# First expert tile in two halves of 256 tokens, round 1 key scores ahead, and another order on VectorE

### What does this kernel compute?

```python
# q, k, v: (4, 8, 768, 48), beta: (4, 8, 768)
k_n = k / (np.linalg.norm(k, axis=-1, keepdims=True) + 1e-06)
for t in range(768):
    y[:, :, t] = einsum('bhd,bhde->bhe', q[:, :, t], state)
    v_old = einsum('bhde,bhd->bhe', state, k_n[:, :, t])
    state = state + beta[t] * einsum('bhd,bhe->bhde', k_n[:, :, t], v[:, :, t] - v_old)
x = y.transpose(0, 2, 1, 3).reshape(3072, 384)
g = np.maximum(x @ w_in, 0.0) ** 2                       # 384 -> 2048
x = g @ w_out                                            # 2048 -> 384
h = np.maximum(np.maximum(x @ w1, x @ w2), x @ w3)       # 384 -> 768, three times
out = h @ w_out2                                         # 768 -> 384
```

### What does the change do?

Tile 0 is computed as 32 blocks of 256 tokens in place of 16 of 512: first the tokens of step 0, then those of step 1, with each weight block loaded once for each half. P follows H by three blocks there. The tile's first half is loaded after Y(0), its second after Y(1), and the list puts Q, R, V, Y and S of step 1 among the first 19 entries of H and P, where they stood ahead of all of them. K(2) and K(3) stand ahead of X(0), in four banks of their own, from which VectorE gathers straight. ScalarE empties both parts of T(0). GpSimd makes the low half of w_out in 16 parts, each after the H of its block. In VectorE's order the steps of round 1's norm and inversion start earlier, an evacuation may come up to 1.0 us (by the model) ahead of the matmuls' end in place of another step of the inversion, and "root" of a later round moves back to behind the round's first step. The diff, cut to its core:

```diff
--- before.py
+++ after.py
@@ -44,8 +44,9 @@
         four = ctx.enter_context(nc.psum_tensor("att", [P, 4, 512], F32))
         att = [four[:, i, :] for i in range(3)]
-        hid = [four[:, 3, :], ctx.enter_context(nc.psum_tensor("hid", [P, 512], F32))[:, :]]
-        acc = [ctx.enter_context(nc.psum_tensor(f"acc{i}", [P, 512], F32)) for i in range(3)]
+        next_four = ctx.enter_context(nc.psum_tensor("acc", [P, 4, 512], F32))
+        hid = [four[:, 3, :], next_four[:, 0, :]]
+        acc = [next_four[:, 1 + i, :] for i in range(3)]
         x_hi = sb("x_hi", [P, KM, TT_], F32R)
         x_lo = sb("x_lo", [P, KM, TT_], F32R)
...
@@ -177,25 +178,58 @@
...
+        HALF_T = TT_ // 2
+        N0 = 2 * NF
+        def step0(t):
+            return NF * (t + 1) if t else 0
+        def tile_of(i):
+            return max(i // NF - 1, 0)
+        def cols_of(i):
+            return slice(HALF_T * (i // NF), HALF_T * (i // NF + 1)) if i < N0 else slice(0, TT_)
+        def in_bank(bank, i):
+            return bank[:, 0:HALF_T] if i < N0 else bank[:, :]
+        def slot(buf, i):
+            return buf[:, i % 4 // 2, HALF_T * (i % 2):HALF_T * (i % 2 + 1)] if i < N0 else buf[:, i % 2, :]
+        def users(i):
+            return max(i - 3, 0) if i < N0 else i - 1
+        def at_once(i):
+            return i < N0 or i % NF < 2
+        def two_on(i):
+            return i >= N0 and i % NF + 2 < NF
         def chain(r):
             more = r + 1 < NR
             if r:
                 out = [("X", r), ("T", r)]
-                out += [("K", 2 * r + 2), ("K", 2 * r + 3), ("root", r + 1)] if more else []
+                out += [("K", 2 * r + 2), ("K", 2 * r + 3)] if more else []
                 if r == 1:
                     out[1], out[2] = out[2], out[1]
                 for s in (2 * r, 2 * r + 1):
                     out += [("R", s), ("V", s), ("Q", s)] if s % 2 == 0 else [("Q", s), ("R", s), ("V", s)]
                     out += [("Y", s), ("S", s)]
-                return out
-            return [("X", 0), ("lo", 0), ("lo", 1), ("lo", 2), ("T", 0), ("mask", 0), ("K", 2), ("V", 0), ("K", 3), ("Y", 0),
-                    ("S", 0), ("Q", 1), ("R", 1), ("V", 1), ("root", 1), ("Y", 1), ("norm", 1), ("S", 1)]
+                return out[:-8] + [("root", r + 1)] * more + out[-8:]
+            return [("X", 0), ("lo", 0), ("lo", 1), ("lo", 2), ("T", 0), ("V", 0), ("root", 1), ("Y", 0), ("S", 0)]
+        def chain_end():
+            return [("Q", 1), ("R", 1), ("V", 1), ("Y", 1), ("S", 1)]
         def feed(t):
-            out = []
-            for f in range(NF + 2):
-                out += [("H", NF * t + f)] if f < NF else []
-                out += [("P", NF * t + f - 2)] if f >= 2 else []
+            out, n, lag = [], NF if t else N0, 2 if t else 3
+            for f in range(n + lag):
+                out += [("H", step0(t) + f)] if f < n else []
+                out += [("P", step0(t) + f - lag)] if f >= lag else []
             return out
         ON_PE = ("K", "X", "T", "Q", "R", "V", "S", "Y")
@@ -213,12 +247,18 @@
                     at += 1
             return out + work[at:]
-        plan = [("K", 0), ("K", 1), ("root", 0), ("norm", 0), ("Q", 0)] + chain(0) + [("x", 0)]
+        EARLY, SWITCH = 0, 19
+        plan = [("K", 0), ("K", 1), ("root", 0), ("norm", 0), ("K", 2), ("Q", 0), ("K", 3)] + chain(0)
+        plan += [("part", f) for f in range(EARLY)] + [("x", 0)]
         for t in range(NR):
             steps = feed(t)
-            if t + 1 < NR:
-                begin, end = (10, 27) if t == 0 else (2, 27)
-                steps = merged(steps, chain(t + 1), begin, end) + [("x", t + 1)]
+            if t == 0:
+                first, rest = steps[:SWITCH], steps[SWITCH:]
+                steps = merged(first, chain_end(), 2, 17) + merged(rest, chain(1), 0, len(rest) - 9) + [("x", 1)]
+                for f in range(EARLY, NF):
+                    steps.insert(steps.index(("H", f - EARLY)) + 1, ("part", f))
+            elif t + 1 < NR:
+                steps = merged(steps, chain(t + 1), 4 if t == 1 else 2, 27) + [("x", t + 1)]
             if t + 1 == NR:
...
-        KA = [("K", 0)] + [w for w in plan if w[0] in "KQ" and w[1] >= 2]
+        KA = [("K", 0)] + [w for w in plan if w[0] in "KQ" and w[1] >= 2 and w != ("K", 3)]
         KA_AT = {w: n for n, w in enumerate(KA)}
-        BANKS, BEFORE = {}, {}
-        ring = [w for w in plan if w[0] in ON_PE and w not in (("K", 0), ("K", 1), ("Q", 0), ("K", 2), ("K", 3), ("S", 0), ("S", 1))]
+        BANKS, BEFORE, last_in = {}, {}, {}
+        BANKS["K", 0], BANKS["K", 1] = (0, 1), (2, 3)
+        BANKS["K", 2], BANKS["K", 3] = (4, 5), (6, 7)
+        for point in ("X", "T", "V", "Y"):
+            BANKS[point, 0] = (0, 1)
+        BANKS["Q", 0] = BANKS["S", 0] = (2, 3)
+        ring = [w for w in plan if w[0] in ON_PE and w not in BANKS]
         for i, w in enumerate(ring):
-            BANKS[w] = (att[2 * i % 3], att[(2 * i + 1) % 3])
-            BEFORE[w] = (ring[i - 2] if i >= 2 else None, ring[i - 1] if i >= 1 else None)
-        BANKS["K", 2] = BANKS["K", 3] = (acc[0], acc[1])
-        BANKS["Q", 0] = (hid[1], acc[2])
-        BANKS["S", 0] = BANKS["S", 1] = (hid[0], hid[1])
-        BANKS["K", 0], BANKS["K", 1] = (att[0], att[1]), (att[2], hid[0])
+            BANKS[w] = (2 * i % 3, (2 * i + 1) % 3)
+        for w in [w for w in plan if w[0] in ON_PE]:
+            BEFORE[w] = tuple(last_in.get(b) for b in BANKS[w])
+            for half, b in enumerate(BANKS[w]):
...
+            us = {"K": 1.3, "X": 2.3, "T": 2.3, "Q": 1.4, "R": 1.3, "V": 1.3, "S": 1.8, "Y": 2.1, "H": 2.05, "P": 2.05}
+            on_ve = {"norm": 2.2, "X": 1.2, "T": 1.2, "Q": 1.4, "R": 1.1, "S": 1.1, "Y": 1.4, "weights2": 2.3, "split": 1.8}
+            out, todo, pe, ve, opening = [], [], 4.0, 4.0, True
...
+                if w == ("x", 0):
+                    pe, opening = max(pe, 70.5), False
                 if what == "root":
                     flush(i, ("gather", 2))
-                    todo += [("norm", i, 0, 2.2)] * (i > 1) + inverse_work(i)
-                    free["norm" if i > 1 else "inv", i, 0] = max(pe, ve) + 1.0
+                    todo += [("norm", i, 0, 2.2)] * (i > 0) + inverse_work(i)
+                    free["norm" if i > 0 else "inv", i, 0] = max(pe, ve) + 1.0
                 elif what == "K" and i % 2 == 1:
                     todo += [("gather", i // 2, b, 1.9) for b in range(3)]
                     free["gather", i // 2, 0] = pe + 1.6
                 if what in on_ve:
                     if what in us:
-                        fill(pe)
+                        fill(pe - (0.0 if opening else 1.0))
                     ve = max(ve, pe) + on_ve[what]
-                    if w not in (("R", 0), ("Q", 0)):
+                    if w not in (("R", 0), ("Q", 0), ("T", 0)):
                         out.append((what, i, 0))
...
@@ -316,7 +365,7 @@
         def emptied(what, n, half):
-            return {"K": [(kk_set, 2 * n + half + 1)], "X": [(x0_set, 2 * n + half + 1), (x1_set, 2 * n + half + 1)],
...
                             sp.dma_start(dst[(e + g) % 2][:, :, at + P * g:at + P * g + P],
                                          src[rows, g].bitcast(F32).rearrange("d (n b) t -> d n (b t)", b=NB)
-                                         ).then_inc(st_y if s > 1 else st_y0_hi[g], 16)
+                                         ).then_inc(st_y if s > 1 else first[g], 16)
             def x_first(j):
                 for g in range(NG):
                     sp.wait_ge(st_y0_hi[g], N_ST // 4 * (j + 1))
                     cols = slice(P * (NG * j + g), P * (NG * j + g + 1))
-                    sp.dma_start(x_hi[:, :, cols].bitcast(F32), xh_v[:, :, cols]).then_inc(ld_x0, 16)
+                    sp.dma_start(x_hi[:, :, cols].bitcast(F32), xh_v[:, :, cols]).then_inc(ld_x0[j], 16)
+                    if j:
+                        sp.wait_ge(st_y0_lo[g], N_ST // 4 * (j + 1))
+                        sp.dma_start(x_lo[:, :, cols].bitcast(F32), xl_v[:, :, cols]).then_inc(ld_x0[j], 16)
             def x_load(t):
...
+            sp.wait_ge(kq_p, 4)
+            transposed(kb, k_t, 3, ld_kb)
             for what, i in plan:
                 if (what, i) in KA_AT and 1 <= KA_AT[what, i] < len(KA) - 1:
                     ka_load(KA_AT[what, i] + 1)
-                if what == "Q" and i == 0:
+                if what == "K" and i == 3:
+                    sp.wait_ge(kk_p, 16)
                     kb_load(1)
-                elif what == "Q" and i + 1 < NS:
+                elif what == "Q" and 0 < i and i + 1 < NS:
...
@@ -488,18 +544,19 @@
                 src, raw, hi, lo = pieces[n]
                 pool.wait_ge(w_hi_set, n + 1)
                 for part in range(W_PARTS):
-                    if n < KM:
-                        at = slice(FF // W_PARTS * part, FF // W_PARTS * (part + 1))
```

(167 more changed lines are left out.)

48 lines of the change are left out of this document (18 added, 30 removed).

### What does the profiler show before the change?

How to read it: one execution, slowest core, us unless ns; L and a number is a source line. 1 busy time by engine, 2 the same in 40 slices (tenths; PEclk the granted TensorE clock), 3 DMA queues, 4 the chain that set the end, 5 groups by cost and what they waited for, 6 DMA issues and landing times.

```text
span 909.9 us, 22364 instructions
## 1 busy us (share of the span) xinstructions
PE 848.4 (93%) x9952; PEld 710.3 (78%) x9952; DVE 433.0 (48%) x604; ACT 318.2 (35%) x522; POOL 182.1 (20%) x143
## 2 busy tenths in 40 slices
PE   3275999999999999999999999999999999999998
PEld 3274877787778777877888887888888888888887
DVE  6966979827961697169711112213232233323332
ACT  3321543354335433543454346642121211212111
POOL 1192322132223122223222314420000000000000
PEclk7565999999999999999999999999999999999999
DMA  9446015513451244125412137012020202010011
GB/s 291 149 121 172 16 55 150 167 44 89 115 155 39 80 132 138 56 79 132 137 59 75 42 121 262 1 31 74 1 70 1 70 1 70 1 30 6 3 34 35
DMA packets 51664, 75.11 MB, mean 83 GB/s; under 512 B 5616, under 2 KB 33136, under 8 KB 51184
## 3 DMA queue, kind: packets, MB, share of 16 engines
q1 hardware_dynamic: 48224, 72.01, 26.8%
q10 hardware_dynamic: 3344, 1.67, 0.7%
HBM read 54.79 MB, written 18.87 MB: 81 GB/s over the span
## 4 chain that ended last, share of the span: by engine, by line
PE 85%; DVE 8%; issue 2%; DMA 2%; ACT 1%; POOL 1%; SPq 0%; ACTq 0%; POOLq 0%; DVEq 0%
PE att L990 46%; PE acc L990 26%; PE hid L990 12%; DVE gb L735 2%; POOL act_lo L502 1%; DMA w_raw<-in_w 1%; DVE bv L895 1%; DMA qb<-in_k_t 1%; ACT act_hi L523 0%; DVE gb L733 0%; DVE gb L768 0%; DMA ka<-in_k_t 0%; ACT am L523 0%; DVE rw L843 0%; DVE rw L832 0%
## 5 line engine op out<-in xcount | busy, mean ns | idle before, releaser
L502 POOL TENSOR_TENSOR act_lo<-act,act_hi 128x512 fp32r<-128x512 f32 x96 | 131.8, 1374 | 386.0 <-ACT act_hi L523 386.0
L523 ACT ACTIVATE act_hi<-act 128x512 fp32r<-128x512 f32 x126 | 79.5, 631 | 222.2 <-DVE act L976 118.5
L976 DVE TENSOR_TENSOR act<-att,act 128x512 f32<-128x512 f32 x72 | 49.8, 692 | 177.9 <-PE att L990 177.9
L990 PE MATMUL acc<-act_hi,w_out_hi 128*128 128x512 f32 x288 | 117.2, 407 | 1.5 <-POOL act_lo L502 0.8
L990 PE MATMUL acc<-act_lo,w_out_hi 128*128 128x512 f32 x288 | 112.5, 391 | 0.0
L990 PE MATMUL acc<-act_hi,w_out_lo 128*128 128x512 f32 x288 | 112.5, 391 | 0.0
L990 PEld LDWEIGHTS acc<-act_hi,w_out_hi 128*128 128x128 f32 x288 | 54.0, 187 | 16.7 <-POOL act_lo L502 4.5
L990 PE MATMUL att<-x_hi,w_in_hi 128*128 128x512 f32 x144 | 58.8, 408 | 6.9 <-DMA x_lo<-x_lo_scratch 6.9
L990 PE MATMUL att<-x_hi,w_lo 128*128 128x512 f32 x162 | 63.3, 391 | 0.0
L990 PE MATMUL att<-x_lo,w_hi 128*128 128x512 f32 x162 | 63.3, 391 | 0.0
L990 PE MATMUL att<-w_in_hi,w_lo 128*128 128x512 f32 x162 | 63.3, 391 | 0.0
(11 more groups left out here) (141 smaller groups left out, 1505.9 us busy)
## 6 DMA issues: line engine op xcount, KB each, us to landing
kb<-in_k_t SPq DMA_DIRECT2D x24, 192.0 KB, 3.5
qb<-in_q_t SPq DMA_DIRECT2D x24, 192.0 KB, 3.4
bv<-in_v_tok SPq DMA_DIRECT2D x12, 384.0 KB, 3.1
kn<-in_k_tok SPq DMA_DIRECT2D x12, 384.0 KB, 3.4
x_hi_scratch<-y_hi SPq DMA_DIRECT2D x48, 96.0 KB, 2.7
x_scratch<-x_out SPq DMA_DIRECT2D x6, 768.0 KB, 3.6
out<-x_out SPq DMA_DIRECT2D x47, 96.0 KB, 2.2
ka<-in_k_t SPq DMA_DIRECT2D x22, 192.0 KB, 3.4
```

The source lines that it names most:

```text
L502: nc.gpsimd.tensor_tensor(act_lo[:, i % 2, :], act[:, i % 2, :], act_hi[:, i % 2, :].bitcast(F32), ALU.subtract).then_inc(gl_set, 1)
L523: return nc.scalar.activation(dst, src, ACT.Copy, scale=scale)
L976: nc.vector.tensor_tensor(a, hid2[(3 * i + j) % 4][:, :], a, ALU.max).then_inc(max_set, 1)
L990: return nc.tensor.matmul(dst, lhsT, rhs, start=start, stop=stop)
```

### How long did it take before?

| what | value |
|---|---|
| median of three runs | 912.18 us (911.42 to 914.59) |
| the profiled execution | 911.73 us, span 909.9 us |
| TensorE busy | 848.4 us, 93% of the span |
| VectorE busy | 433.0 us, 48% |
| ScalarE busy | 318.2 us, 35% |
| GpSimd busy | 182.1 us, 20% |
| share of TensorE in the chain that ended last | 85% (VectorE 8%, issue 2%, DMA 2%) |
| granted TensorE clock, stretch from 74 to 85 us | 0.50 |
| granted TensorE clock, 85 to 100 us, and 100 to 125 us | 0.81, and 1.00 |
| TensorE busy from 74 to 85 us, and from 125 to 150 us | 3.29 of 11.00 us, and 23.45 of 25.00 us |
| VectorE busy from 100 to 125 us, and from 125 to 150 us | 21.44 and 21.12 of 25.00 us |
| time of TensorE's waits from 86 to 440 us, but for the x_lo load | 6.7 us issue, 3.7 us VectorE's bv, 0.3 us VectorE's mt |
| 128x128 weight load, acc from act_hi and w_out_hi, mean | 187 ns |

### What did the forecast say?

TensorE was taken to bound the kernel from the first expert's start, a chain of small steps before it; 18.2 - 6.4 - 6.4 = 5.4 us, plus 1 us or so of waits given back, gave 906.0 us, range 901.0 to 911.0.

### Faster or slower?

The edit saved 1.2% of the run time.

| kernel | median | runs | ratio to the kernel before, 95% interval |
|---|---|---|---|
| before | 911.9 us | 911.42 to 914.59 | |
| after | 900.68 us | 899.78 to 903.16 | 0.9877 (0.986 to 0.9894) |

What follows compares the result with a forecast made beforehand.

Steps and rivals of the forecast that it cites:

- The first H starts near 68 us, 18.2 us earlier: At the first expert's start: its first block of nine matmuls begins near 68 us instead of 86.19, 18.2 us earlier.
- 384 small matmuls move behind the start, 6.4 us: After the first expert's start: step 1's five pieces, 384 small matmuls at 2.14 us per 128, cost 6.4 us.
- Halves cost 6.4 us more, by a straight line through 512 and 384 columns: In tile 0: 32 pairs of 256-column blocks, 1.12 us each against 2.04 per whole, cost 6.4 us more.
- The order gives back 1 us or so of 10.7 us of waits: On VectorE, after the start: earlier round-1 inversion and evacuations ahead of it recover 1 us or so of 10.7 us waits.
- The early start of round 1's inversion helps: In round 1, on VectorE: its inversion starting some 20 us earlier helps give back 1 us or so of waits.
- The other side: weight loads hold the halves: In tile 0: 187 ns weight loads pace 576 matmuls at 150 ns, 15 us more, 921 us; slower chance 0.11.

### Why was the prediction wrong?

I forecast 906.0 us, in a range of 901.0 to 911.0 us; it came to 900.68 us. The direction was right, and the first expert started about as early as I had put it; the value of VectorE's order was not right.

The main cause of the gain is VectorE's order for rounds 2 to 5: when the next round's gathers must be done, and where a model of time puts the steps of its inversion among the evacuations (VectorE's emptying of the banks that TensorE has filled). That order put into the kernel before, with only round 2's gathers and inversion left at their old place, made it faster by 8.0 us (904.2 us beside 912.21 us, ratio 0.9891, interval 0.9853 to 0.9929), and the changed kernel with its old order took 909.8 us, 9.1 us more than with the new one. The halves, the early key scores and the early start alone gave 3 us (ratio 0.9977, interval 0.9957 to 0.9997). The order needs care in round 2: with that round's part moved as well, and the old opening, the kernel took 916.6 us.

Point by point:

- *The first H starts near 68 us, 18.2 us earlier.* H is a block of nine matmuls by which the first expert begins. It started at 67.02 us, 19.2 us earlier. The way there was put together a little differently: y_lo of step 0 ended at 59.2 us, not near 58 us, and the way from there through store and load took 7.9 us, with the 2 us of key-score copies mostly hidden while the store landed.
- *384 small matmuls move behind the start, 6.4 us.* Right: 128 of them took 2.14 us in both kernels.
- *Halves cost 6.4 us more, by a straight line through 512 and 384 columns.* This term was too large: nine matmuls of 256 columns take 1.08 us, not 1.12 us, so the 32 pairs cost 64 x 1.08 - 32 x 2.04 = 3.8 us. The line overstates it, as 1.58 us for 384 columns and 1.08 us for 256 differ by 0.50 us, and 2.04 and 1.58 us by 0.46 us. The Trainium skill ("TensorE: Matmul & The Clock Gate", section "Step-by-step: what each phase is for") has back-to-back matmuls at the time of their columns and some 2.5 ns, 216 ns for 512 columns. The trace has 227 ns for 512 and 120 ns for 256 columns, so a pair of halves costs 13 ns more than a whole and not 2.5 ns; the measurement decides.
- *Not in the sum: what tile 0 loses besides.* Tile 0 is the stretch in which the first expert works on round 0 and the matmuls of round 1 are spread among its own; X(1), the first of them to need round 1's inversion, waits 2.35 us for it. That wait, which went away when the lead of 1.0 us was taken out, and the lower clock behind it (4.89 us in place of 3.24 us) are part of it: tile 0's idle time is 0.4 us more than before (3.29 and 2.91 us), and the clock took 1.65 us. With that, tile 0 adds up: 19.2 - 6.4 - 3.8 - 2.0 = 7.0 us, which is what the stores show.
- *Not in the sum: the load between tile 0 and tile 1.* Between the last H of tile 0 and the first of tile 1 stand only halves, and the loads of x_lo outlast them by 1.6 us and then 0.3 us; the clock falls, and nine matmuls take 1.5 us more. That is nearly all of the 3.5 us by which tile 1 is longer (92.96 us) than in the kernel before with the new order (89.49 us), and one reason why an opening that is 7.0 us ahead at the end of tile 0 is worth 3 us in the end.
- *The order gives back 1 us or so of 10.7 us of waits.* This is the step that failed, mis-sized by 7 to 8 us: the order was worth 8.0 us in the kernel before and 9.1 us in the changed one. The waits stood in the table of the profile before: 6.7 us "issue" and 3.7 us for bv. I took VectorE's nearly full stretch from 100 to 150 us for what bounded them, though most lie from 183 to 460 us, where VectorE is busy for under two thirds of the time, so that the order of its work has room to take them away. Of the nine waits there, 7.9 us in all, none was left after the change. Three of them were for bv, the subtraction after R that V needs, behind three gathers; the six "issue" gaps have no named releaser, but each stands behind an evacuation (of S or Y) that ran late behind inversion steps. The new order has two parts. With the three gathers alone put back ahead of that subtraction the changed kernel took 905.2 us, and its four waits for bv came to 4.4 us; with the model's old table of times, no factor and no lead it took 906.1 us; with all of these, 909.8 us. The lead, by which an evacuation may stand up to 1.0 us early, bought nothing by itself (898.7 us without it).
- *The early start of round 1's inversion helps.* By itself it takes none of the later waits away: with the new opening and the old order, three waits for bv (2.7 us) and 4.7 us of "issue" stood from 180 to 460 us. What it may do is make room for the new order: with round 2's gathers and inversion moved back in the kernel before, X of round 2 waited 8.4 us for its inversion and the kernel took 916.6 us. In the changed kernel that wait isn't there; which part of its opening removes it was not tried.
- *The other side: weight loads hold the halves.* They did not. The loads are recorded at 188 ns, but the matmuls follow each other every 120 ns. The Trainium skill (the same page, section "LDWEIGHTS (loading the stationary operand)") has a load at its columns over 1.2, 107 ns for 128 columns. That the halves run at 120 ns agrees with it, in so far as such a load just hides behind a matmul of 256 columns.

What stays open: how much the opening gives on top of the new order. The medians say 3.5 us (904.2 and 900.7 us) and the profiled spans 4.8 us, but the intervals of the two ratios, 0.9891 (0.9853 to 0.9929) and 0.9877 (0.986 to 0.9894), overlap. Halves and early key scores weren't tried apart, nor were the new table and the factor of 1.2, and the split of the order's gain into its two parts is barely clear of the noise.

### What carries over to other kernels?

Where one engine that works in order both empties the banks of a full TensorE and does long work of its own, add up TensorE's small waits over all rounds before you cost anything else: nine of about 0.9 us each were worth more here than a start 19 us earlier. Put the short evacuation that a matmul waits for ahead of background steps, and feed a model that orders them with measured times, since a gap that it only imagines turns into a wait; but check that the background work still ends before its own user, which cost 8.4 us in one run here, and 2.3 us in the changed kernel itself. Work that starts earlier gives back what it moves behind the start, and finer blocks leave less to hide the next tile's load behind.

### What did the runs show of the hardware?

- A short wait can cost TensorE more than its length. After 2.35 us idle at 102 us, 27 matmuls took 4.89 us in place of 3.24 us, at a granted clock of 0.78 over the 8 us behind; after 1.6 us idle at 176 us, nine took 3.55 us in place of 2.04 us, at 0.57 over 4 us. The two levels that such means lie between are 1.2 and 2.4 GHz. After 2.17 us idle at 340 us, in the changed kernel with the old times, it was 0.64 over 3.5 us. But the waits of about 0.9 us in tiles 2 and 3 of the kernel before left it at 1.00, and so did one of 1.65 us at 238 us: the length of a wait alone doesn't decide.
- A weight load of 128x128 is recorded at 188 ns whether the matmul behind it has 512, 384 or 256 columns, and matmuls of 256 columns follow each other every 120 ns. The recorded length of a load is no bound on the pace.
